# Pooling queries and keys in two steps, on Pool and DVE, in a fused attention and two-MLP kernel

**Profiler page.** One profiled execution on the slowest core, in us unless ns is written; L12 is line 12 of the kernel. 1 busy time (PEld: TensorE's weight loads), 2 busy tenths in 40 slices (PEclk: granted clock), 3 DMA queues, 4 the chain that ended last, 5 costly groups with the idle time before them and its releaser, 6 DMA issues. The chain is left out here.

```text
span 763.3 us, 12099 instructions
## 1 busy us (share of the span) xinstructions
PE 740.4 (97%) x4941; PEld 647.6 (85%) x4941; DVE 308.7 (40%) x556; ACT 233.6 (31%) x532; POOL 168.9 (22%) x219
## 2 busy tenths in 40 slices
PE   6799999999999999999999999999989999999998
PEld 4677777788888888888888888888878888888887
DVE  6888888221122112211131112211077483929281
ACT  3555655311021102111021112111145463727271
POOL 6666667498000000000000001433200000000000
PEclk8899999999999999999999999999999999999999
DMA  9545444144000000000000000110000101010101
GB/s 290 167 148 190 161 150 134 58 137 135 4 1 0 1 1 0 1 1 1 0 1 1 1 1 28 56 56 27 1 1 0 50 1 50 0 50 2 50 1 50
DMA packets 16230, 38.28 MB, mean 50 GB/s; under 512 B 1968, under 2 KB 4528, under 8 KB 16176
## 3 DMA queue, kind: packets, MB, share of 16 engines
q1 hardware_dynamic: 16176, 37.51, 14.8%
HBM read 32.78 MB, written 4.72 MB: 49 GB/s over the span
## 5 line engine op out<-in xcount | busy, mean ns | idle before, releaser
L912 DVE SCALAR_TENSOR_TENSOR h_lo<-ps,h_hi 128x462 fp32r<-128x462 f32 (+1 forms) x80 | 51.1, 639 | 317.5 <-ACT h_hi L739 317.5
L739 ACT ACTIVATE h_hi<-ps 128x462 fp32r<-128x462 f32 (+1 forms) x80 | 44.5, 556 | 342.4 <-PE ps L426 342.4
L424 PE MATMUL ps<-x_hi,wa_a 128*128 128x462 f32 (+1 forms) x320 | 120.2, 376 | 3.0 <-DVE x_lo L905 3.0
L424 PE MATMUL ps<-h_hi,wb 128*128 128x462 f32 (+1 forms) x320 | 119.2, 373 | 0.9 <-DVE xt L899 0.9
L425 PE MATMUL ps<-x_lo,wa_a 128*128 128x462 f32 (+1 forms) x320 | 120.0, 375 | 0.0
L426 PE MATMUL ps<-x_hi,wa_a 128*128 128x462 f32 (+1 forms) x320 | 119.8, 374 | 0.0
L426 PE MATMUL ps<-h_hi,wb 128*128 128x462 f32 (+1 forms) x320 | 119.2, 373 | 0.0
L425 PE MATMUL ps<-h_lo,wb 128*128 128x462 f32 (+1 forms) x320 | 118.5, 370 | 0.0
L376 POOL CAST wa_a<-stage 128x512 fp32r<-128x512 f32 x16 | 9.7, 608 | 297.6 <-PE ps L426 297.6
L424 PEld LDWEIGHTS ps<-x_hi,wa_a 128*128 128x128 f32 x320 | 60.8, 190 | 11.0 <-issue 3.4
L424 PEld LDWEIGHTS ps<-h_hi,wb 128*128 128x128 f32 x320 | 60.3, 188 | 7.7 <-POOL wb L378 1.1
(11 more groups left out here) (95 smaller groups left out, 1069.9 us busy)
## 6 DMA issues: line engine op xcount, KB each, us to landing
stage<-w_slots SPq DMA_DIRECT2D x48, 256.0 KB, 2.7
qk<-qk_t SPq DMA_DIRECT2D x16, 586.0 KB, 5.7
vw<-v_win SPq DMA_DIRECT2D x16, 320.0 KB, 3.0
vg<-v_grp SPq DMA_DIRECT2D x16, 288.0 KB
out_t<-ostage SPq DMA_DIRECT2D x12, 231.0 KB, 2.0
out_t<-ostage SPq DMA_DIRECT2D x4, 230.5 KB, 2.0
out_t<-ostage SPq DMA_DIRECT2D x4, 230.0 KB, 2.0
um<-u_mix SPq DMA_DIRECT2D x1, 320.0 KB, 12.4
```

The source lines that it names most:

```text
L424: t.matmul(dst, w_lo, a_hi, start=start, stop=False)
L739: a.activation(h_hi[:, m % 4, 0:TILES[tile]], h_ps(m, TILES[tile]), ACT.Relu).then_inc(hhi_ready, 1)
L912: v.scalar_tensor_tensor(h_lo[:, m % 4, 0:w], h_ps(m, w), 0.0, h_hi[:, m % 4, 0:w].bitcast(F32), ALU.max, ALU.subtract).then_inc(hlo_ready, 1)
```

**Starting point.**

| | before |
|---|---|
| time, median of 3 (lowest to highest) | 766.58 us (765.8 to 767.7) |
| the profiled execution: its time, its span | 765.08 us, 763.3 us |
| PE busy | 740.4 us (97%) |
| PE weight loads busy | 647.6 us (85%) |
| DVE busy | 308.7 us (40%) |
| ACT busy | 233.6 us (31%) |
| Pool busy | 168.9 us (22%) |

**Computes.**

```python
B, H, S, D = 4, 8, 576, 64; factor = 4
q_d, k_d, v_d = [a.reshape(B, H, S // 4, 4, D).mean(axis=3) for a in (q, k, v)]
out_up = np.repeat(softmax(q_d @ k_d.T / 8) @ v_d, 4, axis=2)
scores = np.where(abs(i - j) < 4, q @ k.T / 8, -1e9)
x = out_up + softmax(scores) @ v             # to (B, S, 512)
u = x + (x.T @ U @ V).T                      # U 576x32, V 32x576
x = u + np.maximum(u @ w_ch1, 0) @ w_ch2     # 512 -> 2048 -> 512
h = np.maximum(x @ w_in, 0)                  # 512 -> 1024
out = (h * sigmoid(conv3(h)) ) @ w_out       # 1024 -> 512
```

**Modification.** Pool adds neighbouring tokens of the queries and keys of a pair into a new buffer (`halve_qk`), and DVE adds what is left (`pool_qk`); the load into the ring now waits for the first step. The split of V for the mixing goes from ACT and DVE to Pool. TensorE makes the pooled scores straight after the local ones, with the mixing's accumulator in PSUM bank 7 instead of bank 2, and the waits that go with that. DVE takes the pooled maxima straight after the local ones. Of the last tile of the first MLP, the rests `x_lo` for the second MLP's first tile are now made by DVE ahead of the adding of the tile's result, not behind it.

```diff
-SPLIT_AT = (2, 4, 6, 8, 10, 12, 13, 14)
+SPLIT_AT = (3, 4, 6, 8, 10, 12, 13, 14)
...
+        qk1 = sb("qk1", [128, 2, 2, 2 * GROUPS], stack=att)
...
         def z_ps(n):
-            return ps[:, 2 if n < NP - 2 else 6, 384:512]
+            return ps[:, 7 if n < NP - 2 else 6, 384:512]
...
             def load_qk(n):
                 if n >= RING:
                     sp.wait_ge(sl_ready, n - RING + 1)
-                    sp.wait_ge(qk_pooled, n - RING + 1)
+                    sp.wait_ge(qk_halved, n - RING + 1)
...
+            def halve_qk(n):
+                r = n % RING
+                pool.wait_ge(qk_loaded[r], 16 * (n // RING + 1))
+                if n >= 2:
+                    pool.wait_ge(qk_pooled, n - 1)
+                tok = qk[:, r, :, FACTOR - 1:FACTOR - 1 + SEQ].rearrange("p a (g f) -> p a g f", f=2)
+                g.tensor_tensor(qk1[:, n % 2, :, :], tok[:, :, :, 0], tok[:, :, :, 1],
+                                ALU.add).then_inc(qk_halved, 1)
...
+            def split_mix():
+
+                pool.wait_ge(vm_loaded, 16)
+                g.tensor_copy(vm4[:], vm[:]).then_inc(vm_hi_made, 1)
+                pool.wait_ge(vm_hi_made, 1)
+                for low in (slice(RANK, 2 * RANK), slice(3 * RANK, 4 * RANK)):
+                    g.tensor_tensor(vm4[low, :], vm[low, :], vm4[low, :].bitcast(F32),
+                                    ALU.subtract).then_inc(vm_made, 1)
+                pool.wait_ge(vm_made, 2)
...
             pool.wait_ge(consts_made, 5)
+            halve_qk(0)
             pool_values(0)
...
             for n in range(NP):
+                if n + 1 < NP:
+                    halve_qk(n + 1)
                 normalise_local(n)
                 if n + 1 < NP:
                     pool_values(n + 1)
                 normalise_pooled(n)
+                if n == 2:
+                    split_mix()
...
             def pooled_scores(n):
...
-                if n >= 4:
-                    pe.wait_ge(zlo_ready, n - 3)
...
             def mix_down(n):
-                pe.wait_ge(dexp_ready, min(n + 4, NP))
-                if n >= NP - 2:
-                    pe.wait_ge(pair_stored, NP)
+                pe.wait_ge(pair_stored, min(n + 2, NP))
+                if n == NP - 1:
                     pe.wait_ge(zlo_ready, n)
...
             for n in range(NP):
                 local_scores(n)
+                pooled_scores(n)
                 if n >= 4:
                     mix_down(n - 4)
                 if n >= 2:
                     transposes(n - 2)
-                pooled_scores(n)
...
-                if n == NP - 1:
-                    pe.wait_ge(zlo_ready, n - 1)
                 hidden(0, n - NP + 3)
...
-                if n == 1:
-                    act.wait_ge(vm_loaded, 16)
-                    a.copy(vm4[:], vm[:]).then_inc(vm_hi_made, 1)
...
             def pool_qk(n):
-                r = n % RING
-                dve.wait_ge(qk_loaded[r], 16 * (n // RING + 1))
+                dve.wait_ge(qk_halved, n + 1)
                 if n >= 2:
                     dve.wait_ge(sd_ready, n - 1)
-                tok = qk[:, r, :, FACTOR - 1:FACTOR - 1 + SEQ].rearrange("p a (g f) -> p a g f", f=FACTOR)
-                v.tensor_reduce(qkd[:, n % 2, :, :], tok, AX_X, ALU.add).then_inc(qk_pooled, 1)
+                v.tensor_reduce(qkd[:, n % 2, :, :], qk1[:, n % 2, :, :].rearrange("p a (g f) -> p a g f", f=2), AX_X,
+                                ALU.add).then_inc(qk_pooled, 1)
...
             for n in range(NP):
                 local_maxima(n)
+                pooled_maxima(n)
                 if n >= 4:
                     residual_z(n - 4)
-                pooled_maxima(n)
-                if n >= 4:
                     add_mix(n - 4, 0)
...
-                if n == 1:
-                    dve.wait_ge(vm_hi_made, 1)
-                    for low in (slice(RANK, 2 * RANK), slice(3 * RANK, 4 * RANK)):
-                        v.tensor_tensor(vm4[low, :], vm[low, :], vm4[low, :].bitcast(F32),
-                                        ALU.subtract).then_inc(vm_made, 1)
...
             for tile in range(NT):
...
+                else:
+                    residual_x(0, NT)
                 dve.wait_ge(chunk_added, tile * MC + MC)
...
-            residual_x(0, NT)
```

More of the change, by code:

```diff
@@ L100, in build @@
         vg = sb("vg", [GH, RING, 2, FACTOR, 128], stack=att)
-        sb("qk_rest", [128, 8 * GROUPS], stack=att)
+        qk1 = sb("qk1", [128, 2, 2, 2 * GROUPS], stack=att)
         vt = sb("vt", [GH, 2, 2, 128], stack=att)
@@ L154, in build @@
         vm_made = sem("vm_made")
+        qk_halved = sem("qk_halved")
         qk_pooled = sem("qk_pooled")
```

**Predicted.** TensorE was taken to bound the kernel almost everywhere, so DVE savings count only where TensorE waits for DVE. The terms 3 + 1 + 2 = 6 us off 766.6 gave 760.5 us, range 756.5 to 764.0.

**Outcome.** New time over old: 1.0047, so close to no change.

| | before | after |
|---|---|---|
| median of 18 runs each (lowest to highest) | 766.31 us (763.62 to 768.93) | 769.85 us (765.99 to 773.85) |
| ratio to before, 95% interval | | 1.0047 (1.0031 to 1.0063) |
| the profiled execution: its time, its span | 765.08 us, 763.3 us | 770.61 us, 768.6 us |
| PE busy | 740.4 us | 743.7 us |
| DVE busy | 308.7 us | 301.1 us |

The change makes the kernel slower by 0.47%, 3.5 us.

A forecast was written before the change was run, and what follows sets the result against it.

The forecast's parts named there:

- The border: Between the two MLPs: TensorE's single 3.0 us idle time, waiting for DVE's last add and rests x_lo, nearly all goes.
- The wait before the pooled scores: Steady pairs: TensorE's 2.9 us wait, 2.5 for the accumulator in the shared PSUM bank, is dropped; part returns, 1 us counted.
- The start: First slices: DVE freed of two 1.24 us subtractions, 1.9 us waiting and about half of each 1.33 us sum; 2 us counted.
- Pool has room for the halving: Each pair: Pool takes over about 1.3 us, having waited 22.0 us for DVE over nine pairs, 2.4 us each.
- The strongest way to be slower: First pairs: Pool, behind a late load or normalisation, delays pooled scores; 6 us lost, about 770 us; chance of slower 0.05.

**Why the prediction was wrong.**

It forecast 760.5 us, 6 us faster: 3 us at the border between the MLPs, 1 us by dropping a wait before the pooled scores, 2 us in the first pairs. The kernel took 769.85 us, 3.5 us slower.

The main cause is the new place of the pooled scores in TensorE's program. In the old place, between the transposes and the first product with V, their 0.71 us ran while ACT copied the transposed probabilities out of PSUM in 0.64 us. Moved to the front, they leave TensorE idle for 0.73 us in each step before that product. With only TensorE's order changed (and the PSUM bank that goes with it) the kernel took 770.34 us against 765.67, a ratio of 1.0062 (1.0046 to 1.0077), and its steps took 8.50 us instead of 8.0. With DVE's new order beside it, it took 770.96 us against 765.59. With the whole change but the halving, steps and wait were the same. The bank is not the cause: with the pooled scores put back and bank 7 kept, the wait for ACT's copy was 1.5 us in the first 180 us, as in the kernel before. Neither is the clock: all four executions with TensorE's order alone had a mean granted clock of 0.987, and the four executions of the kernel before that had the same clock beside them took 765.6 to 766.0 us.

Step by step:

- The border, 3 us off, because the rests `x_lo` are made before the last tile's adds: the mechanism was right, the size too small. In the changed kernel TensorE's 3.0 us of idle time fell to 0.1, and with them went a stretch at the lower clock behind the wait, another 1.7 us, which the step had not counted. With this part of the change alone the kernel took 762.98 us against 765.59, a ratio of 0.9947 (0.9922 to 0.9971).
- The wait before the pooled scores, 1 us off: this step failed, and it decided the outcome. It expected a part of the dropped wait to return as another, so that 1 us of 2.9 would be left, and never asked what the scores were doing in their old place. The wait did go, from 2.9 to 0.0 us between 60 and 170 us; but the wait for ACT's copy in the same stretch rose from 1.5 to 9.2 us. In place of 1 us won, TensorE's new order lost 4.7 us (770.34 against 765.67). The profile before showed it: ACT's copy began when the transposes ended, took 0.64 us, and the product with V that needs it followed the scores without a gap. The Trainium skill, on its page "PSUM — Partial Sum Buffer", section "Engine vs sequencer instructions", says that matmuls start and complete in program order. The trace agrees: in those 0.73 us none of TensorE's later matmuls starts.
- The start, 2 us off, because DVE is relieved of work: no such gain came. DVE's sum did shrink, from 1.33 to 0.74 us, but between 10 and 60 us DVE waited 3.6 us for Pool's half of it. With the pooled scores and maxima back in their old places and all else of the change kept, the ratio was 0.997 (0.9939 to 1.0001); the border's 0.9947 and 2 us more would have made it 0.992. Whether the start also lost time is open. The changed kernel stood 1.9 us behind at pair 4 in its profiled execution, but the kernel with only the border changed, whose program is that of the kernel before up to there, stood 3.2 us behind. The split of V, which cost DVE 2.5 us, costs Pool 0.66 and 2.86 us, and the halvings stand behind it in Pool's program. With the old order of scores and the split on Pool, one execution shows DVE waiting 3.73 us for the halving, TensorE 4.10 us, and a window of 12 us at a granted clock of 0.50 after it; the profiled execution of the changed kernel shows no such stall.
- Pool has room for the halving: right in the middle, in that nothing much was lost; but nothing was won either. With the old order and the split back on ACT and DVE, the halving on Pool gave 761.06 us against 765.67, a ratio of 0.9948 (0.9934 to 0.9962), the same as the border's part without it.

The strongest way to be slower that was named was Pool holding up the pooled scores of the first pairs, and it gave about 770 us. That 769.85 us were measured is a coincidence, as the mechanism was another: TensorE's wait for the pooled sums in the first 180 us was 3.3 us in the changed kernel, and also 3.3 us in the kernels without the halving that have the new order (1.8 us before).

The ratios of the new order alone and of the border's part alone multiply to 1.0076 x 0.9947 = 1.0023; the whole change without the halving measured 1.0028 (1.0007 to 1.0048), the whole change 1.0047 (1.0031 to 1.0063). The remaining 0.24%, 1.8 us, is for the halving, the split and the granted clock together, and as the intervals are as wide as that, it stays open how it is shared. The clock is the likeliest part. Of the 18 executions of the changed kernel 14 had a mean granted clock of 0.984 or less, of the 12 without the halving five; at 0.984 itself the medians of the two are 770.2 and 769.9 us, while the other seven without the halving, at 0.988 and 0.989, have a median of 766.5 us. In the profiled execution, one of those at 0.984, the clock falls behind pair 12 (0.72 between 118 and 130 us); whether it does so there in the others is not shown.

**What to carry to other kernels.**

Before you move a group of instructions forward on an in-order engine, look at what other engines do while it runs: if a copy that the next instruction needs is made in that time, the group is its cover, and the wait saved at its front comes back behind it. Here 0.71 us of matmuls covered a copy of 0.64 us, and moving them cost 0.5 us in every step. Work that is handed to an engine with idle time should not stand in its program ahead of something that another engine waits for: in one execution 3.6 us of splitting on Pool ended in 4.10 us of idle time on TensorE. A wait of TensorE can be worth more than its length, as a stretch at the lower clock can follow it: here 3.0 us of waiting at the border cost 4.7 us.

**What the runs showed of the hardware.**

First, a subtraction on DVE of two SBUF operands, 128x462, took twice its usual time while Pool worked; timeline of the changed kernel:

```profile
112.61 1.26 POOL L363 TENSOR_TENSOR vt<-vg 72x512 f32<-72x512 f32 x1
113.12 1.25 DVE L921 TENSOR_TENSOR x_lo<-xt,x_hi 128x462 fp32r<-128x462 f32 x1
...
113.95 1.00 POOL L369 TENSOR_TENSOR vd<-vt 72x256 f32<-72x256 f32 x1
```

Its median is 0.63 us, and Pool's last line usually takes 0.72. The Trainium skill, on its page "SBUF — State Buffer", section "Who interferes with whom", says that a DVE instruction with two SBUF inputs contends with a GpSimd instruction that reads SBUF, and that the order of issue decides which of the two blocks. The trace agrees in that DVE's subtraction, which began behind a Pool instruction, was longer by 0.6 us, and the Pool instruction that began behind it by 0.3 us. In the kernel before the subtraction began first, and only Pool's instruction was longer:

```profile
106.89 0.63 DVE L905 TENSOR_TENSOR x_lo<-xt,x_hi 128x462 fp32r<-128x462 f32 x1
107.07 1.03 POOL L359 TENSOR_TENSOR vd<-vt 72x256 f32<-72x256 f32 x1
```

Second, idle time of TensorE can cost more than itself. Three of the kernels profiled keep the 3.0 us wait at the border (the kernel before and the two with only the order changed), and each shows a granted clock of 0.86 between 556 and 568 us; the other five, without the wait, show 1.00. In the kernel before, a matmul of the same shape takes 0.59 us in that stretch and 0.37 us behind it. And with the pooled scores put back and all else of the change kept, the mixing of one pair took 2.77 us behind a stall of 4.10 us, in a stretch at half the granted clock; at the full one it takes 1.54 us.
